# A channel product in plain fp32 on two halves of the array's columns, instead of three products of high and low parts

### Which function is being tuned?

```python
def _moe2_ref(x, w_tok1, w_tok2, w_ch1, w_ch2):      # x [2, 768, 512], fp32
    xt = x.transpose(0, 2, 1)
    h = np.maximum(xt @ w_tok1, 0.0) @ w_tok2          # 256 wide: the token product
    u = x + h.transpose(0, 2, 1)
    h2 = np.maximum(u @ w_ch1, 0.0) @ w_ch2            # 1536 wide: first and second channel product
    return (u + h2).astype(np.float32)
```

### What does the change do?

The second channel product takes its two operands as they are, in plain fp32. For each of the two blocks of 128 hidden channels it issues two products of 64 tokens each, one for the lower and one for the upper half of the array's columns (and of the bank's partitions). The high and low parts of the hidden slice and of `w_ch2` are gone, with ScalarE's and VectorE's instructions for them and their memory; ScalarE's ReLU stays. In the token product the terms come in another order, and the wait for the low part stands before the last term. One subtraction on VectorE moves behind another low part.

```diff
-                pe.wait_ge(m_hl, b * KT + (m + 1))
+                pe.wait_ge(m_hh, b * KT + (m + 1))
                 ...
-                last = split3(banks[t % len(banks)], [m], lambda k: tok2_h[:, k, toks], lambda k: tok2_l[:, k, toks],
-                              lambda k: H1_h[:, k, :], lambda k: H1_l[:, k, :], m == 0, m == KT - 1)
+                out = banks[t % len(banks)]
+                mm(out, tok2_h[:, m, toks], H1_h[:, m, :], m == 0, False)
+                mm(out, tok2_l[:, m, toks], H1_h[:, m, :], False, False)
+                if t < 2:
+                    pe.wait_ge(m_hl, b * KT + (m + 1))
+                last = mm(out, tok2_h[:, m, toks], H1_l[:, m, :], False, m == KT - 1)
...
+            def add_rows(out, s, j, cols, start, stop):
+                for k in range(2):
+                    for r in range(2):
+                        toks = slice(j * P + r * HALF, j * P + (r + 1) * HALF)
+                        last = pe.matmul(out[r * HALF:(r + 1) * HALF, cols], HID[s % 2][:, k, toks], C2[s % CSLOTS][:, k, cols],
+                                         start=start and k == 0, stop=stop and k == 1, skip_group_check=True)
+                return last
+
             def second(s, j):
                 if j == 0:
-                    pe.wait_ge(g_lo, 4 * s + 4)
-                    pe.wait_ge(c2_lo, s + 1)
+                    pe.wait_ge(g_hid, 4 * s + 4)
+                    pe.wait_ge(ld_c2[s % CSLOTS], 16 * (s // CSLOTS + 1))
                 ...
-                split3(bank[j], range(2), lambda k: H[0][:, k, toks], lambda k: H[1][:, k, toks],
-                       lambda k: C[0][:, k, :], lambda k: C[1][:, k, :], s % NM == 0,
-                       s % NM == NM - 1 or (s, j) == (STEPS - 2, TQ - 1)).then_inc(g_c2, 1)
+                add_rows(bank[j], s, j, slice(0, DM), s % NM == 0,
+                         s % NM == NM - 1 or (s, j) == (STEPS - 2, TQ - 1)).then_inc(g_c2, 1)
...
             def second_half(half):
                 ...
-                for k in range(2):
-                    for h, c in ((0, 0), (0, 1), (1, 0)):
-                        first, final = half == 1 and (k, h, c) == (0, 0, 0), (k, h, c) == (1, 1, 0)
-                        last = pe.matmul(out, H[h][:, k, toks], C[c][:, k, cols], start=first, stop=final,
-                                         skip_group_check=half == 0)
-                last.then_inc(g_half, 1)
+                add_rows(ps_o if half == 1 else bank[j], s, j, cols, half == 1, True).then_inc(g_half, 1)
...
-            def second_highs(s):
-                act.wait_ge(ld_c2[s % CSLOTS], 16 * (s // CSLOTS + 1))
-                act.activation(C2_h[s % CSLOTS][:, :, :], C2_raw[s % CSLOTS][:, :, :], ACT.Copy).then_inc(c2_hi, 1)
...
-                    act.activation(*own(s, n, half), ACT.Relu).then_inc(g_hi, 1)
+                    act.activation(*own(s, n, half), ACT.Relu).then_inc(g_hid, 1)
...
-            def second_lows(s):
-                dve.wait_ge(c2_hi, s + 1)
-                i = s % CSLOTS
-                dve.tensor_tensor(C2_l[i][:, :, :], C2_raw[i][:, :, :], C2_h[i][:, :, :].bitcast(F32),
-                                  ALU.subtract).then_inc(c2_lo, 1)
...
-            def low(s, i):
-                dve.wait_ge(g_hi, 4 * s + (i + 1))
-                n, half = QUARTERS[i]
-                part = slice(half * GS, (half + 1) * GS)
-                dve.scalar_tensor_tensor(HID_l[s % 2][:, n, part], quarter(s, i), 0.0, HID_h[s % 2][:, n, part].bitcast(F32),
-                                         ALU.max, ALU.subtract).then_inc(g_lo, 1)
```

More of the change, by code:

```diff
@@ L270, in program @@
         p = rows_at(1, rows_at(0, region4))
-        C2_h, C2_l, C2_raw = [None] * CSLOTS, [None] * CSLOTS, [None] * CSLOTS
+        C2 = [None] * CSLOTS
         for i in range(CSLOTS):
[L273 to L278, removed]
+            C2[i], p = at(f"C2_{i}", [P, 2, DM], F32, p)
+        HID, HID_raw = [None] * 2, [None] * 2
+        HID[0], _ = at("HID0", [P, 2, S], F32, hid)
+        HID[1], p = at("HID1", [P, 2, S], F32, p)
         for i in (1, 0):
-            HID_raw[i], _ = at(f"HID_raw{i}", [P, 2, S], F32, p)
-            HID_l[i], p = at(f"HID_l{i}", [P, 2, S], F32R, p)
+            HID_raw[i], p = at(f"HID_raw{i}", [P, 2, S], F32, p)
         assert max(endA, endM, p) <= nc.sbuf_usable_end, (endA, endM, p, nc.sbuf_usable_end)
@@ L317, in program @@
         w_sum = sem("w_sum"); w_sum1 = sem("w_sum1"); w_hi = sem("w_hi"); w_lo = sem("w_lo")
-        c2_hi = sem("c2_hi"); c2_lo = sem("c2_lo")
         v_w = sem("v_w")
@@ L367, in program @@
         g_m = sem("g_m"); g_u1 = sem("g_u1"); g_u2 = sem("g_u2"); g_u3 = sem("g_u3"); g_u4 = sem("g_u4"); g_raw = sem("g_raw")
-        g_hi = sem("g_hi"); g_lo = sem("g_lo")
+        g_hid = sem("g_hid")
         g_c2 = sem("g_c2"); g_o = sem("g_o"); g_last = sem("g_last")
@@ L539, in load_second @@
                     sp.wait_ge(g_c2, TQ * (s - CSLOTS + 1))
-                sp.dma_start(C2_raw[s % CSLOTS][:, :, :].rearrange("p a n -> p (a n)"),
+                sp.dma_start(C2[s % CSLOTS][:, :, :].rearrange("p a n -> p (a n)"),
                              ch2_d[:, (s % NM) * 2 * DM:(s % NM + 1) * 2 * DM]).then_inc(ld_c2[s % CSLOTS], 16)
@@ L1202, in second @@
                     pe.wait_ge(g_o, s // NM * TQ - TQ + (j + 1))
-                toks = slice(j * P, (j + 1) * P)
-                H, C = (HID_h[s % 2], HID_l[s % 2]), (C2_h[s % CSLOTS], C2_l[s % CSLOTS])
-                split3(bank[j], range(2), lambda k: H[0][:, k, toks], lambda k: H[1][:, k, toks],
-                       lambda k: C[0][:, k, :], lambda k: C[1][:, k, :], s % NM == 0,
-                       s % NM == NM - 1 or (s, j) == (STEPS - 2, TQ - 1)).then_inc(g_c2, 1)
+                add_rows(bank[j], s, j, slice(0, DM), s % NM == 0,
+                         s % NM == NM - 1 or (s, j) == (STEPS - 2, TQ - 1)).then_inc(g_c2, 1)
             def second_half(half):
@@ L1217, in second_half @@
                 cols = slice(half * DM // 2, (half + 1) * DM // 2)
-                out = (ps_o if half == 1 else bank[j])[:, cols]
-                toks = slice(j * P, (j + 1) * P)
-                H, C = (HID_h[s % 2], HID_l[s % 2]), (C2_h[s % CSLOTS], C2_l[s % CSLOTS])
-                for k in range(2):
-                    for h, c in ((0, 0), (0, 1), (1, 0)):
-                        first, final = half == 1 and (k, h, c) == (0, 0, 0), (k, h, c) == (1, 1, 0)
-                        last = pe.matmul(out, H[h][:, k, toks], C[c][:, k, cols], start=first, stop=final,
-                                         skip_group_check=half == 0)
-                last.then_inc(g_half, 1)
+                add_rows(ps_o if half == 1 else bank[j], s, j, cols, half == 1, True).then_inc(g_half, 1)
             def between_products(s, i):
@@ L1504, in own @@
             def own(s, n, half):
-                return HID_h[s % 2][:, n, half * GS:(half + 1) * GS], HID_raw[s % 2][:, n, half * GS:(half + 1) * GS]
+                return HID[s % 2][:, n, half * GS:(half + 1) * GS], HID_raw[s % 2][:, n, half * GS:(half + 1) * GS]
             def turned(s, i):
@@ L1519, in _ @@
                     act.wait_ge(g_raw, 4 * s + (i + 1))
-                    act.activation(*own(s, n, half), ACT.Relu).then_inc(g_hi, 1)
+                    act.activation(*own(s, n, half), ACT.Relu).then_inc(g_hid, 1)
                     if i == 0:
                         turned(s, 1)
-                        second_highs(s)
                     if i == 2:
@@ L1739, in second_row_sums, with last_row_sums @@
                 dve.tensor_tensor(W[S1], W[A21], W[A22], ALU.add).then_inc(w_sum1, 1)
+            def last_row_sums():
+                W = [W_raw[1][:, a, :, :] for a in range(NB7)]
                 dve.wait_ge(w_sum1, 2)
                 dve.tensor_tensor(W[S2], W[S1], W[A11], ALU.subtract).then_inc(w_sum1, 1)
-            def last_row_sum():
-                W = [W_raw[1][:, a, :, :] for a in range(NB7)]
                 dve.wait_ge(w_sum1, 3)
@@ L1832, in sequence @@
                 if not more:
-                    last_row_sum()
+                    last_row_sums()
                 for m in range(KT):
@@ L1900, in _ @@
                 dve.tensor_tensor(U3[:, :], Y, U2[:, :], ALU.add).then_inc(g_u3, 1)
-                low(s, 0)
                 dve.wait_ge(g_m, NB7 * s + 5)
@@ L1907, in _ @@
                 dve.tensor_tensor(quarter(s, 2), U3[:, :], Y, ALU.subtract).then_inc(g_raw, 1)
-                low(s, 1)
-                low(s, 2)
                 dve.wait_ge(g_m, NB7 * s + 7)
@@ L1912, in _ @@
                 dve.tensor_tensor(quarter(s, 3), X, U2[:, :], ALU.add).then_inc(g_raw, 1)
-                low(s, 3)
-                second_lows(s)
                 if 2 <= s < 2 + GT:
```

### Where does the old version spend its time?

How to read it: one execution, slowest core, us unless ns; L and a number is a source line. 1 busy time by engine, 2 the same in 40 slices (tenths; PEclk the granted TensorE clock), 3 DMA queues, 4 the chain that set the end, 5 groups by cost and what they waited for, 6 DMA issues and landing times.

```text
span 431.0 us, 8347 instructions
## 1 busy us (share of the span) xinstructions
PE 422.1 (98%) x3224; PEld 363.4 (84%) x3224; DVE 292.6 (68%) x522; ACT 226.1 (52%) x578; POOL 146.4 (34%) x161
## 2 busy tenths in 40 slices
PE   7899999999999999999999999999999999999997
PEld 3569998888777999888877998898999899889886
DVE  4793579885498446976877885767675857565354
ACT  6796567763279646876936452444433324324120
POOL 5898946100248320002392575223212023200000
PEclk8999999999999999999999999999999999999999
DMA  8974380000880500000331003113212162301103
GB/s 284 340 246 136 83 322 2 2 2 0 271 335 8 167 3 0 2 2 0 100 99 49 17 33 99 50 49 97 70 36 91 56 222 65 99 0 50 49 2 146
DMA packets 14799, 39.66 MB, mean 92 GB/s; under 512 B 1656, under 2 KB 3368, under 8 KB 14760
## 3 DMA queue, kind: packets, MB, share of 16 engines
q1 hardware_dynamic: 14328, 38.60, 27.0%
q10 hardware_dynamic: 432, 0.52, 0.3%
HBM read 33.56 MB, written 4.72 MB: 89 GB/s over the span
## 4 chain that ended last, share of the span: by engine, by line
PE 92%; DVE 4%; DMA 1%; issue 1%; ACT 1%; SPq 0%
PE ps_s L802 31%; PE ps_o L802 20%; PE ps_x L802 16%; PE ps_t L802 11%; PE ps_t L991 4%; PE ps_s L977 3%; PE ps_s L978 2%; PE ps_t L874 2%; DMA QT<-in_qT 1%; PE ps_x L1008 1%; DVE nmaxA L1541 1%; ACT PA L1270 1%; DVE vsum L1717 1%; PE ps_s L1082 0%; DVE V_l L1728 0%
## 5 line engine op out<-in xcount | busy, mean ns | idle before, releaser
L1520 ACT ACTIVATE HID_h<-HID_raw 128x384 fp32r<-128x384 f32 x48 | 25.2, 526 | 72.3 <-DVE HID_raw L1897 32.3
L740 POOL TENSOR_TENSOR W_raw<-W_raw 128x256 f32<-128x256 f32 x11 | 12.1, 1097 | 96.8 <-DMA W_raw<-in_ch 86.8
L1270 ACT ACTIVATE PA<-ps_s,nmaxA 128x120 f32<-128x120 f32 x96 | 34.1, 399 | 8.8 <-DVE nmaxA L1541 8.5
L802 PE MATMUL ps_s<-C_h,HID_l 128*128 128x512 f32 x96 | 37.8, 393 | 0.0
L802 PE MATMUL ps_s<-C_l,HID_h 128*128 128x512 f32 x96 | 37.7, 393 | 0.0
L802 PE MATMUL ps_s<-C_h,HID_h 128*128 128x512 f32 x96 | 37.6, 392 | 0.0
L1886 DVE SCALAR_TENSOR_TENSOR HID_l<-HID_raw,HID_h 128x384 fp32r<-128x384 f32 x48 | 27.9, 586 | 12.5 <-ACT HID_h L1520 10.2
L802 PE MATMUL ps_o<-V_h,W_h 128*128 128x384 f32 x96 | 32.8, 342 | 0.1
L1645 DVE TENSOR_REDUCE nmaxM<-ps_s 128x1 f32<-128x640 f32 (+5 forms) x28 | 26.8, 956 | 9.0 <-PE ps_s L978 8.8
L802 PE MATMUL ps_o<-V_h,W_l 128*128 128x384 f32 x96 | 32.4, 337 | 0.0
L802 PE MATMUL ps_o<-V_l,W_h 128*128 128x384 f32 x96 | 32.3, 337 | 0.0
(11 more groups left out here) (271 smaller groups left out, 1245.6 us busy)
## 6 DMA issues: line engine op xcount, KB each, us to landing
VW<-in_vw SPq DMA_DIRECT2D x12, 512.0 KB, 8.4
W_raw<-in_ch SPq DMA_DIRECT2D x12, 512.0 KB, 3.5
C_raw<-in_ch SPq DMA_DIRECT2D x12, 512.0 KB, 3.9
VT<-in_vT SPq DMA_DIRECT2D x8, 384.0 KB, 8.0
out_x<-US SPq DMA_DIRECT2D x11, 256.0 KB, 3.0
QT<-in_qT SPq DMA_DIRECT2D x7, 384.0 KB, 6.6
KP<-in_kT SPq DMA_DIRECT2D x6, 384.0 KB, 6.9
raw<-in_tok SPq DMA_DIRECT2D x4, 384.0 KB, 3.1
```

Source lines behind the costliest of these rows:

```text
L802: return pe.matmul(out, lhsT, rhs, start=start, stop=stop)
L1270: last = act.activation(PA[:, u % NPA, j, :], ps_s[u % 2][:, j % 2, (j // 2) * KC:(j // 2 + 1) * KC], ACT.Exp, bias=nmaxA[:, u % 4, j:j + ...
L1520: act.activation(*own(s, n, half), ACT.Relu).then_inc(g_hi, 1)
```

### How fast was the old version?

| what | value |
|---|---|
| time, median of 3 runs | 430.8 us (430.65 to 432.31) |
| profiled execution: its own time, its span | 432.81 us, 431.0 us |
| busy: TensorE, its weight loads | 422.1 us (98%), 363.4 us (84%) |
| busy: VectorE, ScalarE, GpSimd | 292.6 us (68%), 226.1 us (52%), 146.4 us (34%) |
| chain that ended last: TensorE, VectorE | 92%, 4% of the span |
| mean granted TensorE clock, of full speed | 0.996 |
| TensorE busy from 300 to 420 us | 20.00 us of every 20 us |

### Faster or slower?

New time over old: 1.088, so slower.

The changed kernel takes 469.1 us (median of 4 runs, 468.51 to 470.4) against 431.3 us for the kernel before beside it: a ratio of 1.088, 95% interval 1.0845 to 1.0913. It is slower by about 38 us.

The account below looks back on a forecast made before the run. The prediction took TensorE alone to bound the last stage: 430.8 us before, plus 28 for the second product's records and 9 for changes of form, gives about 467 us, 8 times in 10 between 453 and 482 us.

Parts of the forecast that it names:

- TensorE sets the end: Last stage, twelve steps: TensorE alone sets the pace, so removing VectorE's and ScalarE's high and low part work buys nothing.
- The records' own price: Second product: eight fp32 records of 0.22 us make a share 1.76 us against 1.38; 72 shares cost 28 us more.
- The change of form: Last stage: entering and leaving the half-column form costs 0.2 us a group, some 45 groups, 9 us in all.
- A price that grows with the columns: Group ends in the second product: what is left running grows with the columns, making the kernel 475 to 480 us.
- The way to a faster kernel: Second product: long records on two halves run side by side at 0.229 us, about 405 us; faster by over 0.5%: 0.08.
- The token product: Token product: its first terms wait for less, but that wait was a few tenths of a microsecond at most.

### Why was the prediction right?

The main cause: plain fp32 makes the second product slower on TensorE, which alone sets the end of this stage. The second product has 72 shares of 512 columns and 128 tokens, each over two blocks of hidden channels. The six products of high and low parts take 1.38 us for a share. The two plain fp32 products in their place leave two records each in the profile and take 1.72 us, whether over the whole array (four records of 0.43 us) or as four products on its halves (eight records, in pairs side by side). The halves add 0.35 us for every group of shares, for going into that form and out of it. One part at a time, by the medians:

| kernel | us | step |
|---|---|---|
| before | 430.8 | |
| with only the token product's part | 429.8 | -1.0 |
| the whole change, but fp32 over the whole array | 453.2 | +23.4 |
| the whole change, on the halves | 469.1 | +15.9 |

- **TensorE sets the end, and the work taken from the other engines buys nothing.** Right but for a small rest: VectorE was busy 40 us less and ScalarE 12 us less, and the chain in the steps is TensorE's products one after another. Summed along that chain, the 72 shares take 99.8 us with only the token product's part changed and 123.7 us in plain fp32 over the whole array, 23.9 us more; the block products between them take 0.4 us less (83.8 against 84.2 us). So the missing splits give back half a microsecond at most.
- **The records' own price, predicted +28 us.** A little too high: the change to fp32 over the whole array, with the splits gone, cost 23.4 us (453.2 against 429.8 us). A record was taken as 0.22 us, four times what each further record of 128 columns cost in the sums of values (0.055 us); it measured 0.2145, so 72 shares should cost 72 x (1.72 - 1.38) = 24.5 us more, or 23.9 us by the sums along the chain. The Trainium skill says in "FP8 and Floating Point Precision", section TensorE Precision Notes, that true fp32 takes four passes through the array; the traces agree roughly, with 0.86 us for a whole-array fp32 product of 512 columns against 0.229 us for one of the parts.
- **The change of form, predicted 0.2 us a group, 9 us in all.** Mis-sized: it is 0.35 us, and going back to the whole array took 15.9 us off, against 15.4 for 44 groups (four in each of eleven steps). The price could have been read before the run. The trace before has a group of 24 short fp32 records between products that start 0.23 us apart: the product ahead starts at 106.01, the second one behind at 108.14 us. The group's slot is thus from 106.24 to 107.91, 1.67 us, and 24 x 0.055 leave 0.35. The prediction counted 0.14 us from the first start of the group to the next start and 0.1 us behind it, left out the 0.1 us in front of it, and rounded down. This error of -7 us and that of +4 or 5 us on the records nearly cancelled; that 467 us came within about 2 us of the measured 469.1 is in part luck.
- **A price that grows with the columns of the records that a group leaves running at its end (475 to 480 us).** Did not happen: 0.35 us with records of 128 columns (the kernel before) and with records of 512.
- **The way to a faster kernel, about 405 us: long records at 0.229 us each, two at a time.** Did not happen. They do run two at a time, but each takes 0.43 us: with all records sent to one half the kernel took 594.2 us and a share 3.43 us; two side by side make 0.2145. The halves double the rate at which records pass, and the split doubles their number.
- **The token product, "a few tenths of a microsecond at most".** Somewhat low: this part alone made the kernel 1.0 us faster, at least in part because one subtraction no longer stands ahead of a low part that TensorE waits for.

What stays open is how the 1.0 us of the token product's part divides between the order of the terms and the subtraction that was moved.

### What carries over to other kernels?

Where TensorE sets the end, a plain fp32 product replaced three products of high and low parts only at a loss (1.72 against 1.38 us for the same share), however much work it took from other engines. Splitting a product of 128 tokens over two halves of the array doubled the records that run at once and the records to run, so it won nothing and paid for every change of form. Where halves are needed, put their products in few long groups: two groups a step in place of four took 464.4 against 469.1 us, though a wait for VectorE took part of the gain back. Price such a group from the steady pace before it to the steady pace after it, not from its own first start.

### What did the hardware show that was not expected?

- The halves of the array work side by side in both orders of issue that were run: with both products of one half (four records) issued ahead of the other half's, a first share still took 1.87 us and the kernel 469.15 us. Since eight records at 0.43 us each fit there only in pairs, the second half must have started well before the first had finished its four; six such records took 1.51 us from the first start to the last end, and four on one half 1.88 us. The Trainium skill says in "TensorEngine Tiling (Array Packing)", section Key Properties, that different tiles can load weights and multiply in parallel; the trace agrees, 1.72 us on two halves against 3.43 us on one.
- Going from the whole array to halves and back costs 0.35 us (in the chain of waits 0.15 us in the piece of the group's first share and 0.2 us in that of the block product behind it), the same for groups of 8 and of 24 records. The same section of that page of the Trainium skill says that a change of tiling mode drains TensorE; the price agrees with a pause of that kind, but no run here shows what the array does in it.
